# Linear attention and two expert layers: the copy of the key-value sums is put between the reciprocal and the two products that use it

**Profiler page.** The page is one execution under the profiler, slowest core; times in us unless marked ns, Lnnn a source line. Parts: engine busy times, 40 slices in busy tenths (PEclk is TensorE's granted clock), DMA queues, the critical chain, the costliest instruction groups (busy, mean ns, idle before and its releaser), DMA issues. The chain is left out here.

```text
span 1868.2 us, 30416 instructions
## 1 busy us (share of the span) xinstructions
PE 1768.0 (95%) x9360; PEld 1421.7 (76%) x9361; DVE 1138.9 (61%) x1792; ACT 757.9 (41%) x1689; POOL 393.2 (21%) x516
## 2 busy tenths in 40 slices
PE   8999999996999999999999999999589999999997
PEld 7888888884777777777777777777468888888885
DVE  6888888885777777777777777676632222222222
ACT  6666766663444444444444444443111111111111
POOL 2222222221222222222222222200111221222121
PEclk9999999998999999999999999999889999999999
DMA  4434344432444343535353444410565115111510
GB/s 151 155 117 154 123 147 133 137 109 74 165 156 160 135 163 123 191 118 180 130 184 118 175 138 155 143 46 1 203 228 209 45 39 214 45 45 39 215 46 28
DMA packets 75924, 239.96 MB, mean 128 GB/s; under 512 B 9390, under 2 KB 9518, under 8 KB 70768
## 3 DMA queue, kind: packets, MB, share of 16 engines
q1 hardware_dynamic: 66928, 209.87, 32.2%
q0 software_dynamic: 8960, 29.63, 4.5%
HBM read 144.04 MB, written 96.21 MB: 129 GB/s over the span
## 5 line engine op out<-in xcount | busy, mean ns | idle before, releaser
L718 PE MATMUL ps_h<-x_hi,w_in_split 128*128 128x512 f32 x1152 | 389.5, 399 | 15.8 <-POOL x_lo L646 11.3
L732 PE MATMUL ps_y<-w_out_split,g_hi 128*128 128x512 f32 x1152 | 357.3, 391 | 11.7 <-DVE g_lo L934 11.7
L718 PEld LDWEIGHTS ps_h<-x_hi,w_in_split 128*128 128x128 f32 x1152 | 217.2, 189 | 93.8 <-issue 27.8
L677 POOL TENSOR_TENSOR e_split<-e_raw,e_split 128x512 fp32r<-128x512 f32 x128 | 165.5, 1293 | 578.2 <-ACT e_split L823 578.2
L732 PEld LDWEIGHTS ps_y<-w_out_split,g_hi 128*128 128x128 f32 x1152 | 214.6, 188 | 63.9 <-DVE g_lo L934 19.8
L817 ACT ACTIVATE angle<-angle,half_pi 128x512 f32<-128x512 f32 x144 | 104.3, 724 | 375.2 <-DVE angle L957 375.2
L718 PE MATMUL ps_h<-x_lo,w_in_split 128*128 128x512 f32 x576 | 225.6, 392 | 0.0
L732 PE MATMUL ps_y<-w_out_split,g_lo 128*128 128x512 f32 x576 | 224.5, 390 | 0.0
L1239 PE MATMUL ps_out<-w_sb,t_hi 128*128 x624 | 199.4, 400 | 1.8 <-DVE t_lo L1406 1.8
L1226 PE MATMUL ps_hid<-w_sb,r_hi 128*128 x624 | 175.6, 403 | 2.6 <-DVE r_lo L1386 1.7
L934 DVE TENSOR_TENSOR g_lo<-g,g_hi 128x512 fp32r<-128x512 f32 x144 | 130.6, 907 | 74.5 <-ACT g_hi L799 70.1
(11 more groups left out here) (167 smaller groups left out, 2928.3 us busy)
## 6 DMA issues: line engine op xcount, KB each, us to landing
expert_weights_split<-e_split SPq DMA_DIRECT2D x128, 512.0 KB, 3.8
w_sb<-expert_weights_split SPq DMA_DIRECT2D x40, 1024.0 KB, 5.9
e_raw<-in_moe_w SPq DMA_DIRECT2D x128, 256.0 KB, 3.0
vv<-in_v_pad SPq DMA_DIRECT2D x32, 640.0 KB, 3.9
place<-in_qk_t SPq DMA_DIRECT2D x16, 576.0 KB, 6.5
qk<-in_qk_t SPq DMA_DIRECT2D x16, 576.0 KB, 6.6
x_transposed<-room POOLq DMA_DIRECT2D x32, 288.0 KB, 6.1
place<-x_transposed SPq DMA_DIRECT2D x9, 1024.0 KB, 7.5
```

The source lines that it names most:

```text
L677: nc.gpsimd.tensor_tensor(e_split[f % 2][:, 1, :], e_raw[f % 2][:, :], e_split[f % 2][:, 0, :].bitcast(F32), ALU.subtract).then_inc(elo_do ...
L718: ins = nc.tensor.matmul(ps_h[bank(f)][:, :], w, x[:, c, :], start=(c == 0 and w is hi and x is x_hi), stop=(c == KD - 1 and w is lo))
L732: ins = nc.tensor.matmul(ps_y[j][:, :], x, wout_s[:, f, s, :], start=(f == 0 and n == 0), stop=(f == FT - 1 and n == 2))
```

**Timings so far.**

| what | value |
|---|---|
| median of 3 runs | 1872.11 us (1869.73 to 1874.26) |
| the profiled execution's own time | 1869.81 us |
| span of the profiled execution | 1868.2 us |
| TensorE (PE) busy, share of the span | 1768.0 us, 95% |
| VectorE (DVE) busy, share of the span | 1138.9 us, 61% |
| ScalarE (ACT) busy, share of the span | 757.9 us, 41% |
| 60 to 430 us (attention): PE, DVE, ACT busy | 350.76, 305.62, 249.88 us of 370 |
| 60 to 430 us: granted TensorE clock | 1.00 |
| reciprocal, 64 of them | 1953 ns each |
| copy of the key-value sums, 32 of them | 692 ns each |

**Reference program.**

```python
def phi(x):
    proj = np.einsum('bhsd,df->bhsf', x, w_phi)
    proj = proj - np.max(np.abs(proj), axis=-1, keepdims=True)
    return np.concatenate([np.exp(proj), np.exp(-proj)], axis=-1)
q_p, k_p = (phi(q), phi(k))
kv = np.einsum('bhsf,bhsd->bhfd', k_p, v)
z = np.sum(k_p, axis=2)
num = np.einsum('bhsf,bhfd->bhsd', q_p, kv)
den = np.einsum('bhsf,bhf->bhs', q_p, z)[..., None] + 1e-06
attn_out = num / den          # batch 8, heads 8, seq 576, head_dim 64
```

**Patch.**

`copy_kv` no longer stands behind `normalise(1)` as a whole, but inside it, behind the reciprocal and ahead of the two products. In steps where `normalise(1)` has nothing to do, it stands where it stood.

```diff
-                        def normalise(c):
+                        def normalise(c, between=lambda: None):
                             if not (mid, last)[c]:
+                                between()
                                 return
                             j, (jn, jpar) = (m, mp) if c == 0 else (m - 1, (n - 1, par))
                             dve.wait_ge(den_done, 4 * j + 2 * c + 2)
...
                                 wait(dve, xo_stored[jpar], 16 * jn)
+                            between()
                             for h in range(2):
                                 on = slice(h * DH, (h + 1) * DH)
                                 nc.vector.tensor_tensor(xo[jpar][on, c * HS:(c + 1) * HS], ps_num[h][on, 0:HS],
...
                         subtract_max(0)
                         subtract_max(1)
-                        normalise(1)
-                        copy_kv()
+                        normalise(1, between=copy_kv)
                         subtract_max(2)
                         normalise(0)
```

**Forecast.** The prediction took TensorE to pace attention at about 13.2 us a pair, waiting for the key-value copy; numerators some 0.33 us earlier over some 30 pairs give 10 us, later stages unchanged: 1862 us, from 1855 to 1870.

**Effect.** The kernel now needs 0.74% less time.

The changed kernel takes 1857.99 us (median of 4 runs, 1856.88 to 1858.66) against 1871.62 us before (4 runs, 1869.73 to 1874.26): ratio 0.9926, 95% interval 0.9908 to 0.9943, so 13.6 us faster.

The account below looks back on a forecast made before the run.

Parts of the forecast that it names:

- Two other waits lie just behind: Attention numerators: last query exponential and first delayed product both reach TensorE near 311.6, so not all of 0.61 us is gained.
- The mis-sized term: Hand-over to TensorE's numerators: exponential and product both reach it about 0.25 us after ending, so numerators start 0.33 us earlier.
- the gain of 10 us: Attention stage: numerators start some 0.33 us earlier in each of some 30 pairs, giving 10 us.
- Little should come back: VectorE in attention: products move by 0.9 us, following subtraction about 0.2 us, against a later 1.40 us wait before the reciprocal.
- The way to a slower end: Attention: VectorE becomes the loop setting the pair; 0.3 us lost per pair ends at about 1882 us; slower given 0.04.

**Why the prediction was right, and which term was mis-sized.**

**The main cause.** The change takes TensorE's wait for the key-value copy out of the attention. Before, VectorE ran two products, 0.94 us together, between the arrival of the sums and their copy, and TensorE stood 0.61 to 0.63 us for the copy in a usual pair, 18.7 us in 29 pairs. After the change it stands 0.17 us in a usual pair, 5.8 us in 29, for ScalarE's last exponential of the queries, and a pair takes 12.71 instead of 13.18 us. With the wait alone taken away and VectorE left in its old order (the first-half numerators read the sums of the pair before) the kernel took 1857.84 us, as good as the 1857.99 us of the change. With VectorE in the new order but TensorE released only after both products, it took 1868.07 us, so that about 10 of the 13.6 us were gone again.

**"Two other waits lie just behind" was right, but only one of them stops the gain.** The forecast held that the last exponential and the first of the two products would stop it together. It is the exponential: with the wait for it put off to the second head, the remaining 0.17 us vanish and the kernel takes 1852.67 us. The first product is a hair's breadth behind; in that kernel it ends 0.05 us before the numerators start, without showing as idle time of the matmuls.

**The mis-sized term.** The forecast took 0.25 us from the end of an instruction to TensorE's start, read off one copy (311.70 to 311.95), and applied it to the exponential and the product as well. In the changed kernel the exponential ends at 302.57 and the numerators start at 302.71, which is 0.14 us. So the numerators start 0.43 us earlier, not 0.33, and 0.10 us in 29 pairs are 2.9 of the 3.6 us by which the gain of 10 us was forecast too small; the rest is within the spread of the runs. The Trainium skill, "Perfetto Trace Analysis", section "Per-instruction lifecycle: what the profiler-reported window actually captures", says that the time in which a semaphore's update spreads lies outside the recorded window of an instruction. The trace agrees that a gap is there, 0.05 to 0.25 us here; how much of it is the semaphore's no run shows. Nor is it one figure for each producer: behind the same copy it was 0.25 us in the pairs of the loop and 0.11 us in a pair outside it (35.58 to 35.69), both in the kernel before.

**"Little should come back" was right.** The forecast held that VectorE's later products would cost little, because it had 1.40 us to spare before the next reciprocal. That wait shrank to 0.77 us and never reached zero, and the kernel with the old order on VectorE and without the wait for the copy was no faster than the change (1857.84 against 1857.99 us), so the later products cost nothing that these runs can show. TensorE's waits ahead of the numerators fell by 13.8 us (23.1 to 9.3), and the dense layer starts 14.1 us earlier.

**The way to a slower end was named but not entered.** It was that VectorE, idle until the sums arrive and late with the products, sets the pace. VectorE does stand about 0.2 us for the sums in each pair, but inside its slack. How near this end lies is shown by the copy put one instruction earlier, ahead of the reciprocal: VectorE then waits 2.43 us with the 1.95 us reciprocal still to do, the products come 2 us late, and the kernel takes 1937.57 us (one run).

**What to carry to other kernels.**

On an engine that serves another in program order, put the instruction that the pacing engine waits for ahead of those that only free a buffer later, but behind long work that can run while its input is still on the way: here the slot between reciprocal and products was worth 13.6 us, and the slot before the reciprocal cost 66 us against the old order (1871.56 to 1937.57). Before pricing such a move, list every wait of the released instruction with its end time; the gain is the distance to the next of them, with the hand-over measured at that very wait. Waits asked for too early, such as one for all chunks where the first head reads one, are then the next thing to look at (5.3 us here).

**What the runs showed of the hardware.**

- The hand-over from the recorded end of an instruction to TensorE's start is no constant. In the pairs of the loop it was 0.25 us behind the copy of 128x512 (kernel before, 311.70 to 311.95), 0.14 us behind the exponential of 128x384 (changed kernel, 302.57 to 302.71) and 0.06 us behind the product of 64x288 (TensorE released after both products, 309.10 to 309.16). In the steps that the kernel writes out ahead of and behind its loop, it was 0.11 us behind the copy (35.58 to 35.69 and 428.88 to 428.99, kernel before), 0.05 us behind the exponential (415.71 to 415.76, changed kernel) and 0.14 us behind the product (425.06 to 425.20, release after both). So the producer alone doesn't set it. Why it differs was not tried.
- Idle time of about 2 us per pair can cost more than itself. With the copy ahead of the reciprocal, TensorE stood 1.93 us, the granted clock was 0.60 in the next 3.5 us and 0.50 in the 0.6 us behind them, and the eight numerator matmuls took 3.55 us. In the same kernel other pairs with the same wait took 2.21 us for those eight matmuls (at 295.72 and 326.37 us), so not every such gap brings the clock down. In the kernels whose usual pairs wait 0.63 us or less, the granted clock was 1.00 over 60 to 400 us. That the gap is the cause was not tried by itself.
